# Another order of the products in an attention head, and plain DMAs for inverses, projection and weights

## The diff under test

It has three parts. The order of the units in a head is another, with ScalarE's and VectorE's orders changed to go with it. The inverse denominators are loaded by two DMAs in place of one, and the projection from an array that holds it twice. The feed-forward weights come from one array, prepared on the host, with one DMA a tile in place of two.

```diff
-HEAD = [("MAX", 1, 0), ("SCORES", 0, 0), ("MAX", 1, 1), ("SCORES", 0, 1), ("SCORES", 0, 2), ("MAX", 1, 2), ("MAX", 1, 3),
-        ("PV", -1, 3), ("BITS", 2, 0), ("PV", -1, 4), ("PV", -1, 5),
-        ("SCORES", 0, 3), ("MAX", 1, 4), ("SCORES", 0, 4), ("MAX", 1, 5),
-        ("DEN", -1, 0), ("PV", 0, 0), ("PV", 0, 1), ("PV", 0, 2),
-        ("MAX_T", 1, 0), ("SCORES", 0, 5)]
+HEAD = [("MAX", 1, 0), ("MAX", 1, 1), ("PV", -1, 3), ("PV", -1, 4), ("BITS", 2, 0), ("PV", -1, 5),
+        ("SCORES", 0, 0), ("MAX", 1, 2), ("SCORES", 0, 1), ("SCORES", 0, 2), ("MAX", 1, 3), ("SCORES", 0, 3),
+        ("SCORES", 0, 4), ("MAX", 1, 4), ("SCORES", 0, 5), ("MAX", 1, 5),
+        ("DEN", -1, 0), ("PV", 0, 0), ("PV", 0, 1), ("PV", 0, 2), ("MAX_T", 1, 0)]
...
-                sp.dma_start(w_raw[j][:, 1, :].rearrange("p (c f) -> p c f", f=P), w_in_v[j]).then_inc(w_loaded[j % W_AHEAD], 16)
-                sp.dma_start(w_raw[j][:, 3, :], w_out_v[j]).then_inc(w_loaded[j % W_AHEAD], 16)
+                sp.dma_start(w_raw[j][:, 1:4:2, :], w_tiles[j]).then_inc(w_loaded[j % W_AHEAD], 16)
...
-                sp.dma_start(rden_rows[:, :], den_rows[2 * pair:2 * pair + 2, :].unsqueeze(1).broadcast_to([2, D, S]))\
-                    .then_inc(s_["rden_loaded"], 16)
+                for u in range(2):
+                    row = den_rows[2 * pair + u:2 * pair + u + 1, :]
+                    sp.dma_start(rden_rows[u * D:u * D + D, :], row.broadcast_to([D, S])).then_inc(s_["rden_loaded"], 16)
...
-                sp.dma_start(pj[:, :], proj.unsqueeze(0).broadcast_to([2, D, BITS])).then_inc(s_["const_loaded"], 16)
+                sp.dma_start(pj[:, :], proj_2).then_inc(s_["const_loaded"], 16)
...
 # ScalarE, one head
-                exponential(n)
-                exponential(n + 1)
                 if h + 2 < HEADS:
                     round_qk(h + 2)
                     k_rows(h + 2)
-                exponential(n + 2)
+                if h:
+                    eps_term(h - 1)
+                exponential(n)
+                exponential(n + 1)
                 if h % 2 and 5 <= h < 5 + 2 * EARLY:
                     high_of_w(h // 2 - 2)
                 if h == HEADS - KC:
                     high_of_first_x()
-                if h:
-                    eps_term(h - 1)
+                exponential(n + 2)
                 exponential(n + 3)
-                if h:
-                    outputs(h - 1)
-                else:
+                if h == 0:
                     q_rows(1)
                 exponential(n + 4)
                 if h + 2 < HEADS:
                     copy_bits(h + 2)
                 if h:
+                    outputs(h - 1)
+                exponential(n + 5)
+                if h:
                     denominators(h - 1)
                 if h + 2 < HEADS:
                     q_rows(h + 2)
-                exponential(n + 5)
...
 # VectorE, one head
-                if a < HEADS:
-                    for t in range(3):
-                        maximum(a, t)
                 if b < HEADS:
                     low_qk(b)
                 if a < HEADS:
-                    maximum(a, 3)
-                if h % 2 and h >= 3:
-                    inverse_den(h // 2 - 1)
+                    for t in range(4):
+                        maximum(a, t)
                 if b < HEADS:
                     bits(b)
                 if a < HEADS:
                     maximum(a, 4)
+                if h % 2 and h >= 3:
+                    inverse_den(h // 2 - 1)
+                if a < HEADS:
                     maximum(a, 5)
...
+    inputs["proj_2"] = np.concatenate([inputs["proj"], inputs["proj"]])
+    w_in = inputs["moe_w_in"].reshape(KC, P, FT, P).transpose(2, 1, 0, 3).reshape(FT, P, DM)
+    inputs["w_tiles"] = np.stack([w_in, inputs["moe_w_out"].reshape(FT, P, DM)], axis=2)
```

More of the change, by code:

```diff
@@ L85, with build @@
 PSUM_AT = {x: n for n, x in enumerate(PSUM_ORDER)}
-def build(nc, qk_t, v, proj, w_in, w_out, w_skip, w_gate, gate_rows, w1, w2, out, y_rows):
+def build(nc, qk_t, v, proj_2, w_tiles, w_skip, w_gate, gate_rows, w1, w2, out, y_rows):
     ctx = ExitStack()
@@ L264, in build @@
         v_h = v.rearrange("b h (p t) d -> (b h) p t d", t=QT)
-        w_in_v = w_in.rearrange("(c p) (j f) -> j p c f", p=P, f=P)
-        w_out_v = w_out.rearrange("(j p) n -> j p n", p=P)
         def pool_settled(eng):
@@ L583, in normalise @@
             def normalise(pair):
-                pool.wait_ge(s_["rden_loaded"], 16 * (pair + 1))
+                pool.wait_ge(s_["rden_loaded"], 32 * (pair + 1))
                 pool.wait_ge(s_["od_ready"], 4 * pair + 4)
@@ L766, in high_of_w @@
             def high_of_w(j):
-                act.wait_ge(w_loaded[j % W_AHEAD], 32 * (j // W_AHEAD + 1))
+                act.wait_ge(w_loaded[j % W_AHEAD], 16 * (j // W_AHEAD + 1))
                 act.activation(W[:, j, 0:4:2, :], w_raw[j][:, 1:4:2, :], ACT.Copy).then_inc(s_["w_high"], 1)
@@ L1559, in _ @@
             over_further(pe, further)
-_INS = ["qk_t", "v", "proj", "moe_w_in", "moe_w_out", "moe2_w_skip", "moe2_w_gate", "gate_rows", "moe2_w1", "moe2_w2"]
+_INS = ["qk_t", "v", "proj_2", "w_tiles", "moe2_w_skip", "moe2_w_gate", "gate_rows", "moe2_w1", "moe2_w2"]
 def kernel(**inputs):
```

## The program it belongs to

```python
q_bucket = np.sum((q @ proj > 0) * powers, axis=-1)      # 6 sign bits; k_bucket likewise
mask = q_bucket[:, :, :, None] == k_bucket[:, :, None, :]
scores = np.where(mask, scale * q @ k.T, -1e9)           # per head 768 x 768, head_dim 64
scores = scores - np.max(scores, axis=-1, keepdims=True)
attn = np.exp(scores); attn = attn / (attn.sum(-1) + 1e-9)
x = attn @ v                                             # then (1536, 512)
h = x @ w_in; g = np.where(h > 0, h, np.exp(np.minimum(h, 0)) - 1); y = g @ w_out
# then: skip score, gate, and for each expert relu(y @ w1[e]) @ w2[e], weighted, added to y
```

## Baseline

| | |
|---|---|
| median of 3 runs | 638.26 us (636.84 to 641.44) |
| the profiled execution's own time | 636.14 us |
| its span | 633.7 us |
| TensorE busy | 606.1 us, 96% |
| VectorE busy | 366.9 us, 58% |
| ScalarE busy | 290.8 us, 46% |
| GpSimd busy | 241.1 us, 38% |
| mean granted TensorE clock | 0.976 |

### Profiler output for the unedited kernel

The page is one execution under the profiler, slowest core; times in us unless marked ns, Lnnn a source line. Parts: engine busy times, 40 slices in busy tenths (PEclk is TensorE's granted clock), DMA queues, the critical chain, the costliest instruction groups (busy, mean ns, idle before and its releaser), DMA issues.

```text
span 633.7 us, 8469 instructions
## 1 busy us (share of the span) xinstructions
PE 606.1 (96%) x3196; PEld 473.9 (75%) x3196; DVE 366.9 (58%) x579; ACT 290.8 (46%) x415; POOL 241.1 (38%) x180
## 2 busy tenths in 40 slices
PE   8879999999989899999999999999999989999996
PEld 7656666655656555888888888888888888999995
DVE  6757678887667631455432566637863347666561
ACT  3437677767567554555434333343333222333430
POOL 6346678888687695034020100000000338211111
PEclk9779999999898999999999999999999979999999
DMA  4143353454332205431024000016556149998000
GB/s 124 32 110 87 78 146 98 123 139 100 104 99 55 65 7 157 138 114 39 2 100 182 2 0 1 0 40 244 199 200 198 67 167 369 400 391 312 16 12 26
DMA packets 43050, 75.16 MB, mean 119 GB/s; under 512 B 9246, under 2 KB 19486, under 8 KB 43010
## 3 DMA queue, kind: packets, MB, share of 16 engines
q1 hardware_dynamic: 40850, 69.47, 34.1%
q0 software_dynamic: 1280, 3.65, 1.6%
q10 hardware_dynamic: 880, 1.50, 1.0%
HBM read 59.27 MB, written 8.44 MB: 107 GB/s over the span
## 4 chain that ended last, share of the span: by engine, by line
PE 93%; issue 3%; DVE 2%; DMA 1%; POOL 0%; ACT 0%; ACTq 0%; POOLq 0%; DVEq 0%
PE banks L1364 21%; PE banks L1372 21%; PE banks L1321 10%; PE banks L1509 9%; PE banks L1530 7%; PE banks L1308 7%; PE banks L1284 6%; PE banks L1309 6%; PE banks L1332 2%; PE banks L1271 2%; PE banks L1339 1%; PE banks L1290 1%; PE banks L1496 1%; DMA x_rows<-y_rows,gather_rows 1%; PE banks L1400 1%
## 5 line engine op out<-in xcount | busy, mean ns | idle before, releaser
L1364 PE MATMUL banks<-x_hi,w_split 128*128 128x512 f32 x384 | 126.4, 390 | 0.9 <-ACT probs L739 0.9
L575 POOL TENSOR_TENSOR probs_sum<-probs_sum,probs 128x768 f32<-128x768 f32 x64 | 111.0, 1734 | 30.1 <-ACT probs L739 27.8
L1372 PE MATMUL banks<-w_split,g_hi 128*128 128x512 f32 x384 | 118.6, 390 | 0.0
L939 DVE TENSOR_REDUCE row_max<-banks 128x1 f32<-128x768 f32 x96 | 90.9, 955 | 44.9 <-PE banks L1284 43.3
L1109 DVE SCALAR_TENSOR_TENSOR g<-g,banks 128x512 f32<-128x512 f32 x48 | 33.0, 687 | 133.4 <-ACT g L843 133.4
L739 ACT ACTIVATE probs<-banks 128x768 f32<-128x768 f32 x96 | 77.4, 810 | 54.7 <-PE banks L1309 53.6
L840 ACT ACTIVATE g<-banks 128x512 f32<-128x512 f32 x48 | 28.7, 598 | 157.0 <-PE banks L1364 156.9
L1364 PEld LDWEIGHTS banks<-x_hi,w_split 128*128 128x128 f32 x384 | 72.1, 188 | 17.3 <-ACT probs L739 1.2
L1372 PEld LDWEIGHTS banks<-w_split,g_hi 128*128 128x128 f32 x384 | 71.7, 188 | 14.8
L1308 PE MATMUL banks<-q_lo_hi_T,k_hi_lo_T 128*128 128x384 f32 x192 | 74.0, 385 | 1.0 <-issue 0.4
L1364 PE MATMUL banks<-x_lo,w_split 128*128 128x512 f32 x192 | 74.7, 389 | 0.0
(11 more groups left out here) (161 smaller groups left out, 895.3 us busy)
## 6 DMA issues: line engine op xcount, KB each, us to landing
expert_w<-in_moe_w SPq DMA_DIRECT2D x32, 1024.0 KB, 7.9
qk_T<-in_qk_t SPq DMA_DIRECT2D x14, 384.0 KB, 3.4
w_raw<-in_moe_w_in SPq DMA_DIRECT2D x16, 256.0 KB, 3.8
w_raw<-in_moe_w_out SPq DMA_DIRECT2D x16, 256.0 KB, 4.9
v_nat<-in_v SPq DMA_DIRECT2D x16, 192.0 KB, 3.7
k_hi_lo_T<-q_hi_rows_T SPq DMA_DIRECT2D x16, 192.0 KB, 2.5
k_hi_lo_T<-q_lo_hi_T SPq DMA_DIRECT2D x16, 192.0 KB, 2.6
rden_rows<-den_rows SPq DMA_DIRECT2D x8, 384.0 KB
```

What stands on the lines that cost most here:

```text
L575: pool.tensor_tensor(total, before_it, part, ALU.add).then_inc(s_["sum_step"], 1)
L939: dve.tensor_reduce(mx[:, t:t + 1], psum("MAX", h, t), AX.XY, ALU.max).then_inc(s_["max_done"], 1)
L1364: mm = pe.matmul(banks[:, g % 2, 0:BN], w, x, start=(c == 0 and i == 0), stop=(c == KC - 1 and i == 2))
L1372: mm = pe.matmul(banks[:, 2 + t, :], g, W[:, j, part, :], start=(j == 0 and i == 0), stop=(j == FT - 1 and i == 2))
```

## Measured

New time over old: 1.0161, so slower.

The changed kernel takes 649.92 us (median of 4 runs, 647.98 to 650.67) against 639.55 us for the kernel before in the same comparison: ratio 1.0161, 95% interval 1.0113 to 1.0209. It is slower by 10.4 us, outside the range of 623 to 648 us, and on the other side.

The account below looks back on a forecast made before the run. The prediction took TensorE to bound the attention, at 14.0 us a head. Its terms summed to 638.3 - 7.7 (bit waits) - 4.5 (SCORES 0) + 8.4 (PV wait) = 634.5 us, range 623 to 648 us.

Parts of the forecast that it names:

- The wait of the first PV for the outputs: Start of a head: TensorE's first product with v waits for ScalarE to empty its bank, 0.6 us a head, 8.4 us added.
- ScalarE's side: From the end of SCORES 4, exponential 4, both DMA issues and the outputs take about 0.2 + 0.8 + 1.1 + 1.2 = 3.3 us.
- TensorE's own work up to there: After SCORES 4: MAX, SCORES, MAX, the switch to tiled products and DEN take roughly 2.4 to 2.7 us.
- SCORES 0: Its 0.32 us wait for VectorE's minus maxima goes, as six units now stand between: 0.32 x 14 = 4.5 us saved.
- the forecast's other terms: The 7.7 us of mask bit waits and 4.5 us of waits for VectorE's minus maxima, both taken off 638.3 us.
- All waits for the bits: First MAX of a head waiting for mask bits from ScalarE's two DMAs: all 7.7 us between 40 and 245 us saved.
- The DMA parts: Weight loads and inverses' load end no long wait of TensorE, so they were given nothing directly.
- upside: If the inverses' one broadcast DMA had been holding up the small bit copies, the attention would gain several us more.
- The strongest way to the other side: ScalarE becomes the limit: PV waits 1.4 us a head, half the bit waits go, 638.3 - 3.9 - 4.5 + 19.6 = 649.5 us.

## Review

### Why the prediction was wrong

The main cause of the outcome: ScalarE moves the outputs of a head out of PSUM behind its two DMA issues for the mask bits, so the first product with v (PV) of the next head, which overwrites that bank, waits 0.7 to 1.4 us in 13 heads. With the 0.6 us of the last head, which were there before, that is 15.2 us in all. With outputs and copies exchanged, and nothing else, the kernel took 634.7 us in place of 649.9 us, and the wait was 0.6 us.

Point by point:

- **The wait of the first PV for the outputs was predicted at 0.6 us a head, 8.4 us in all. This step failed, by its size, and it is the one behind the outcome:** it measured 15.2 us. ScalarE's side was forecast at 3.3 us from the end of SCORES 4, with 1.1 us for the two DMA issues. The row read from the kernel before had them at 0.73 and 0.74 us, 1.5 us together. In an ordinary head of the changed kernel SCORES 4 ends at about 121.50 us, exponential 4 at 122.34, the issues at 123.79, the outputs at 125.05, and PV starts at 125.20, 3.7 us after SCORES 4. TensorE's own work up to there (MAX, SCORES, MAX and DEN) ended at 123.81, 2.3 us after SCORES 4, where 2.4 to 2.7 were forecast. These two errors have the same direction, and the wait was taken from the friendly end of its own bounds (0.6 where 3.3 less 2.4 is 0.9); so 1.39 us came out as 0.6. The row from the kernel before with the outputs ending 0.11 us ahead of PV's weights had already said that there was no room: each microsecond by which the outputs moved later was going to be a wait.
- **SCORES 0 was to gain 0.32 us a head, 4.5 us in all. This step failed too, and by more:** nothing was gained, and 4.9 us of new waits came up at SCORES. The 0.32 us were the wait of a weight load for VectorE's minus maxima. It stands in 8 heads of the kernel before, and the trace shows no idle time of the matmuls behind it. An ordinary head without other waits took 12.85 us; now it takes 14.18 us with a PV wait of 1.36, which leaves 12.82 us. The new waits, in five heads, are for ScalarE's exponentials. In four of them, of 0.8 us each, they follow the rounding of a weight tile, which ScalarE does between the second and third exponential. That cause was read from the trace and not tried alone. With the PV wait gone the forecast's other terms give 638.3 - 7.7 - 4.5 = 626.1 us; the kernel with outputs and copies exchanged took 634.7.
- **All waits for the bits, 7.7 us, were forecast as saved, since the copies would start 1.2 us earlier.** The number held: after 40 us of the span none is left. The reason given is not the one that did it. From the end of SCORES 4 to the end of the second issue it took 3.0 us in the head read before and 2.3 us in an ordinary head after, so the copies came 0.7 us earlier. Of the 7.7 us, 7.3 were in three heads, in which the copies took 4.9 to 5.1 us from the end of the second issue to the first MAX, where 1.6 to 2.6 us were enough otherwise. With outputs and copies exchanged, that time is 2.2 to 2.9 us, hardly more than in the old order, and there is still no wait. What the new order changed is the place of the inverses' load: it was issued in between the copies (182.38 us, with issues at 182.18 and 182.94) and now goes out 2 us behind them (82.91 us, with the second issue's end at 80.93), because VectorE makes the inverses later. With the new order and the old broadcast load, too, no wait for bits is left after 40 us; with the old order and the load split in two, 4.4 us are left. That the place of the load is the cause was not tried alone. The three long heads of 16.6, 17.1 and 14.9 us became 14.2, 15.4 and 12.1 us.
- **The DMA parts were given nothing, with an "upside" if the broadcast had been holding up the bit copies.** This upside was there, in the kernel before already. In the old order the DMA parts alone gave 633.0 us (ratio 0.9863), the split of the inverses' load alone 635.0 us (0.9910). In the new order they are worth more: without them it took 674.8 us. By the trace, the copy of K that the bit copies wait for then landed after 11.5 us, which held ScalarE, and with it the outputs: PV waited 4.7 to 5.3 us in four heads and 2.8 us in a fifth.
- **The strongest way to the other side was given as 649.5 us, with a PV wait of 1.4 us a head.** The result was 649.9 us, and 1.3 to 1.4 us was the wait in heads that have no other ScalarE wait. The mechanism of this sentence is the one that the exchange confirmed. That the total met it so closely is luck: its wait totalled 19.6 us against 15.2, and it let only half of the bit waits go and kept the gain at SCORES.
- **The start was in no term.** From the first MAX_T to the third it took 35.8 us in place of 32.5, 3.3 us more. BITS of the third head now comes earlier than its load (1.8 us of wait), and the first MAX at 40 us waits 4.0 us, where it waited 3.2, for an exponential that stands behind late issues of bit copies.

A rough sum of these: PV 6.2 us more than forecast (14.6 new, not 8.4), SCORES 9.4 us, the start 3.3 us, less some 3 us that the long heads gave back beyond their waits, make 16 us; the forecast missed by 15.4.

By the parts: the new order on the new DMAs cost 649.9 - 633.0 = 16.9 us by the medians. In the traces the feed-forward block starts 14.1 us later (252.1 and 238.0 us), and the exchange of outputs and copies takes back 13.0 us of this. What is left of the order is 1.1 us in the traces, 1.7 us by the medians and 4.8 us by the ratios (0.9938 and 0.9863); the two kernels were not run in one comparison, and no part of the order as such was shown to gain. The later start and the waits at the weight tiles are the places where the trace shows that difference, but they were not taken away one by one.

### What to carry to other kernels

When an instruction list is reordered, look in the old timeline for waits that are zero by a hair: a read of PSUM that ends 0.1 us before the bank is overwritten has no slack, and whatever is put ahead of it, DMA issues too, comes back in every iteration. Put reads that free a bank ahead of DMA issues that have microseconds to spare. Test such a change in halves as well as whole, since a slow transfer that one order hides can cost three times as much in another.

### What the runs showed of the hardware

**A broadcast DMA whose outer dimension is 2 ran at a small part of the bandwidth, and what was issued behind it landed late.** With the new order and the old DMAs, between 93 and 97 us of the span, when hardly anything but the end of this load was under way, the DMA engines' mean share was 0.15 at 57 GB/s:

```profile
93.00:97.00 4.00, 3.26 (x17) 2.12 (x16) 3.92 (x6) 1.62 (x2) 3.18 (x3) 1.00 0.15 57
```

(The window, length, busy time and instructions of PE, PEld, DVE, ACT and POOL, granted clock, DMA share, GB/s.) At some 50 GB/s its 384 KB take about 8 us, an estimate from these figures. Split in two halves with an outer dimension of 64 each, each half landed 3.8 us after its issue (median, old order with all DMA changes). The Trainium skill, "DMA: Bandwidth & Descriptors", section "Why a DMA increments its semaphore by 16 and not by 1", says that the number of DMA engines a transfer uses is the largest, up to 16, that divides the slowest dimension of both sides. By that rule the old form has 2 engines, a share of 2/16 = 0.125, and each half of the new one has 16. The trace agrees: the share read is 0.13 in a quiet stretch of the kernel before (216 to 219 us, at 51 GB/s) and 0.15 here. Of the six transfers issued behind the broadcast five landed after 9.6 to 11.8 us, where the medians of the same transfers in that run are 2.9 to 5.4 us; one landed after 3.7 us.

**A DMA issue holds up what stands behind it on its engine.** Each issue took ScalarE 0.73 to 0.76 us, though the copy it starts is 36 KB. The two in a head are 1.5 us, as long as nearly two exponentials of 0.81 us. The place decides whether they cost anything: ahead of the outputs they held them up until 123.88 us, 1.54 us after the exponential had ended; behind the outputs they ran beside them, the first issue at 114.98 us and the outputs from 115.11.

**A pause could cost more than itself.** In the kernel before, in the head with the wait of 2.33 us, the matmuls behind it started 0.32 us apart where they start 0.17 us apart otherwise, at a mean granted clock of 0.90 over that head and 0.56 between 159.3 and 163 us: matmuls ran at the level of 1.2 GHz in place of 2.4 GHz. With the new order and the old DMAs, after 4.69 us of idle TensorE, the granted clock was 0.52 between 101 and 104 us. The long heads' 16.6 and 17.1 us hold this beside the wait: 3.7 and 4.2 us over an ordinary head, for waits of 2.33 and 2.54 us. It is not so each time: after the third such wait, of 2.46 us, the granted clock stayed at 1.00, and the head of 14.9 us was 2.7 us over the 12.2 us that it takes with the load split.
